# Attention, routed experts and an MLP on one Trainium2 core: the order of DVE and ACT work at the start of the last layer, two late weight splits cut in halves, and three row-turning points moved

### Which function is being tuned?

```
x = attention(q, k, v, tau)           # 32 heads, 576 x 64; scores under max - tau are dropped
x = x as (2304, 512)
e = argmax(x @ w_gate); x = gate * (max(x @ w1[e], 0) @ w2[e])     # 8 experts, F = 1024
h = x @ w_in                          # (2304, 512) @ (512, 2048)
g = h - tanh(h)
out = g @ w_out                       # (2304, 2048) @ (2048, 512)
```

### What was edited?

Four edits, all in the last layer:

1. DVE runs blocks 0 and 1 of group 0 ahead of the last item's `copy_y`; ACT runs `high_gT` of block 0 ahead of the last `store_rows`. For this `gT` becomes two tensors: `gT_even` on memory that chunks 0 and 1 of w_out have left, and `gT_odd` where `gT` lay. The first `high_gT` into `gT_odd` waits until the last item's `down` is done.
2. Chunks 2 and 3 of w_out are split in four halves of 1024 columns, after blocks 2, 4, 6 and 8, on both ACT and DVE; PE's waits on `w_out_ready` count accordingly.
3. `TURN_AT` is (7, 10, 13), in every group but the last.
4. `keep_tokens` follows it, from after block 7 to after block 6.

```diff
-    TURN_AT = (8, 10, 12)
+    TURN_AT = (7, 10, 13)
+    HALVES = 2
...
-        SPLIT_AFTER = {3: 2, 6: 3}
+        SPLIT_AFTER = {2: (2, 0), 4: (2, 1), 6: (3, 0), 8: (3, 1)}
+
+        def piece_of(q, half):
+
+            return (0, CHUNK) if half is None else (half * CHUNK // HALVES, CHUNK // HALVES)
+
+        def w_out_pieces(q, half):
+
+            return q + 1 if half is None else 2 + HALVES * (q - 2) + half + 1
...
# mlp_down, on PE
-                    pe.wait_ge(w_out_ready, b // BPC + 1)
+                    pe.wait_ge(w_out_ready, (1, 2, 4, 6)[b // BPC])
...
# DVE
-            def mlp_group(g):
+            def mlp_group(g, between_blocks=None):
                 for b in range(NB):
+                    if b == 2 and between_blocks is not None:
+                        copy_y(between_blocks)
                     subtract_tanh(g, b, None if g == 0 and b == 0 else block_back(g, b, 1))
                     if g == 0 and b in SPLIT_AFTER:
-                        low_w_out(SPLIT_AFTER[b])
+                        low_w_out(*SPLIT_AFTER[b])
...
             low_hT(t + 1)
-            copy_y(t + 1)
-
-            for g in range(NG):
+            mlp_group(0, between_blocks=t + 1)
+            for g in range(1, NG):
                 mlp_group(g)
...
# ACT, high_gT
                 act.wait_ge(g_ready, k + 1)
+                if k == 1:
+                    act.wait_ge(items_done, ITEMS + 1)
...
# ACT, mlp_group
                     tanh(g, b)
-                    if g == 0 and b == 1:
-                        store_rows(ITEMS - 1)
                     if b in TURN_AT and g + 1 < NG:
                         high_x2T(g + 1, TURN_AT.index(b))
                     if not (g == 0 and b == 0):
                         high_gT(*block_back(g, b, 1))
+                    if g == 0 and b == 1:
+                        store_rows(ITEMS - 1)
```

More of the change, by code:

```diff
@@ L114, in attention_moe_mlp @@
         rec = sb("rec", [P, UNITS])
-        x2T_odd = at_once([("x2T_odd", [P, 2, DC, GW], F32R)])[0]
+        x2T_odd, gT_even = at_once([("x2T_odd", [P, 2, DC, GW], F32R), ("gT_even", [P, 2, GW], F32R)])
         x_sb = sb("x_sb", [P, TILES, XW])
@@ L217, in attention_moe_mlp @@
         sb("h_sb_rest", [P, F - 2 * GW])
-        gT = sb("gT", [P, 2, 2, GW], F32R)
-        sb("hT_rest", [P, 2 * F - 4 * GW])
+        gT = (gT_even, sb("gT_odd", [P, 2, GW], F32R))
+        sb("hT_rest", [P, 2 * F - 2 * GW])
         h_sq = sb("h_sq", [P, 2, GW])
@@ L1097, in mlp_down @@
                         at = in_ring((E + 1) % 2, pw, b * DM)
[L1098 removed]
+                        mm = pe.matmul(out_bank(j), gT[b % 2][:, px, j * P:(j + 1) * P], ring[:, at:at + DM],
                                        start=(b == 0 and px + pw == 0), stop=(b == NB - 1 and px == 1))
@@ L1392, in low_gT, with low_w_out @@
                 dve.wait_ge(gT_high, NB * g + b + 1)
[L1393 to L1400, removed]
+                low_of(gT[b % 2][:, 1, :], poly[:, b % 2, :], gT[b % 2][:, 0, :]).then_inc(gT_ready, 1)
+            def low_w_out(q, half=None):
+                at, n = piece_of(q, half)
+                high = in_ring((E + 1) % 2, 0, q * CHUNK + at)
+                low = in_ring((E + 1) % 2, 1, q * CHUNK + at)
+                dve.wait_ge(w_out_high, w_out_pieces(q, half))
+                low_of(ring[:, low:low + n], raw_late[:, q, at:at + n], ring[:, high:high + n]).then_inc(w_out_ready, 1)
             def subtract_tanh(g, b, between=None):
@@ L1637, in high_x2T, with high_w_out @@
                 act.activation(x2T_of(g, 0, j), by_chunks(x2_bank(g, j)), ACT.Copy).then_inc(x2T_high, 1)
-            def high_w_out(q):
-                high = in_ring((E + 1) % 2, 0, q * CHUNK)
+            def high_w_out(q, half=None):
+                at, n = piece_of(q, half)
+                high = in_ring((E + 1) % 2, 0, q * CHUNK + at)
                 act.wait_ge(late_landed[q], 16 * loads_of(E + 1, q))
-                act.activation(ring[:, high:high + CHUNK], raw_late[:, q, :], ACT.Copy).then_inc(w_out_high, 1)
+                act.activation(ring[:, high:high + n], raw_late[:, q, at:at + n], ACT.Copy).then_inc(w_out_high, 1)
             def tanh(g, b):
@@ L1659, in high_gT @@
                         act.wait_ge(o_psum, GT * (earlier + 1))
-                act.activation(gT[:, b % 2, 0, :], poly[:, b % 2, :], ACT.Copy).then_inc(gT_high, 1)
+                act.activation(gT[b % 2][:, 0, :], poly[:, b % 2, :], ACT.Copy).then_inc(gT_high, 1)
             def copy_out(g):
@@ L1679, in mlp_group @@
                         high_gT(*block_back(g, b, 1))
+                    if g == 0 and b == 1:
+                        store_rows(ITEMS - 1)
                     if g == 0 and b in SPLIT_AFTER:
-                        high_w_out(SPLIT_AFTER[b])
+                        high_w_out(*SPLIT_AFTER[b])
             act.wait_ge(map_ready, 2)
```

### What does the profiler show before the change?

One profiled execution on the slowest core, in us unless ns is written; L12 is line 12 of the kernel. 1 busy time (PEld: TensorE's weight loads), 2 busy tenths in 40 slices (PEclk: granted clock), 3 DMA queues, 4 the chain that ended last, 5 costly groups with the idle time before them and its releaser, 6 DMA issues.

```text
span 1095.2 us, 18401 instructions
## 1 busy us (share of the span) xinstructions
PE 1046.0 (96%) x5908; PEld 870.1 (79%) x5909; DVE 674.7 (62%) x1378; ACT 469.6 (43%) x943; POOL 784.4 (72%) x793
## 2 busy tenths in 40 slices
PE   6999999999984999999999999999999999999997
PEld 5767777777662788888888888889989999999995
DVE  5777777777765132322224225987877878778774
ACT  5777777777753112222222223433333333333332
POOL 5788888666631776977899802878878788787885
PEclk9999999999997899999999999999999999999999
DMA  6453554533582554634564521010000100000000
GB/s 119 117 136 98 142 153 108 136 92 85 131 298 97 193 202 156 233 126 179 179 222 168 212 79 55 1 30 10 20 30 20 39 10 20 29 20 11 10 20 29
DMA packets 100295, 110.01 MB, mean 100 GB/s; under 512 B 64704, under 2 KB 64704, under 8 KB 99712
## 3 DMA queue, kind: packets, MB, share of 16 engines
q1 hardware_dynamic: 84752, 79.15, 24.6%
q10 hardware_dynamic: 12352, 19.73, 5.3%
q0 software_dynamic: 3120, 10.24, 2.5%
HBM read 68.01 MB, written 27.32 MB: 87 GB/s over the span
## 4 chain that ended last, share of the span: by engine, by line
PE 80%; POOL 5%; DVE 5%; issue 4%; ACT 3%; DMA 1%; SPq 0%; POOLq 0%; ACTq 0%; DVEq 0%
PE ps L1083 17%; PE ps L1098 16%; PE ps L1064 12%; PE ps L1042 11%; PE ps L906 7%; PE ps L885 6%; PE ps L871 5%; PE ps L1052 2%; PE ps L892 1%; POOL x_sorted L760 1%; PE ps L918 1%; POOL k_low L656 1%; ACT pT_b L1517 1%; PE ps L1031 1%; PE ps L1074 1%
## 5 line engine op out<-in xcount | busy, mean ns | idle before, releaser
L1098 PE MATMUL ps<-ring,gT 128*128 128x512 f32 x864 | 216.7, 395 | 2.9 <-DVE gT L1356 2.8
L1098 PEld LDWEIGHTS ps<-ring,gT 128*128 128x128 f32 x864 | 159.6, 188 | 33.9 <-DVE gT L1356 3.5
L800 POOL TENSOR_SCALAR x_sb<-h_sq 128x384 f32<-128x384 f32 x96 | 149.3, 1555 | 8.1
L1064 PE MATMUL ps<-ring,hT 128*128 x600 | 143.1, 394 | 1.0 <-DVE hT L1356 0.9
L1042 PE MATMUL ps<-ring,xT 128*128 x600 | 143.1, 394 | 0.9 <-DVE xT L1356 0.8
L609 POOL TENSOR_TENSOR ring<-x_sb,ring 128x2048 fp32r<-128x2048 f32 x30 | 138.1, 4603 | 2.5
L1167 DVE SCALAR_TENSOR_TENSOR probs<-ps,thresh,probs 128x576 f32<-128x576 f32 x144 | 115.6, 812 | 38.7 <-ACT probs L1498 25.3
L797 POOL TENSOR_SCALAR poly<-h_sq 128x384 f32<-128x384 f32 x96 | 59.3, 618 | 104.3 <-ACT h_sq L1649 94.5
L1042 PEld LDWEIGHTS ps<-ring,xT 128*128 128x128 f32 x600 | 111.2, 189 | 23.3 <-issue 1.5
L1064 PEld LDWEIGHTS ps<-ring,hT 128*128 128x128 f32 x600 | 110.8, 188 | 23.7 <-issue 1.5
L871 PE MATMUL ps<-k_hl,q_dup 128*128 128x288 f32 (+1 forms) x640 | 117.5, 314 | 4.4 <-issue 3.2
(11 more groups left out here) (179 smaller groups left out, 1591.6 us busy)
## 6 DMA issues: line engine op xcount, KB each, us to landing
x_sb<-in_moe_w_dram SPq DMA_DIRECT2D x26, 1024.0 KB, 6.1
q_dup<-q_dup SPq DMA_DIRECT2D x30, 288.0 KB, 3.7
x_sorted<-y_sb ACTq DMA_DIRECT2D x1, 6425.0 KB, 27.4
y_ranked<-y_sb ACTq DMA_DIRECT2D x25, 256.5 KB, 3.9
xs<-x_sorted ACTq DMA_DIRECT2D x22, 257.0 KB, 2.8
k_hl<-k_low SPq DMA_DIRECT2D x30, 160.0 KB, 2.4
v_in<-in_v_dram SPq DMA_DIRECT2D x32, 128.0 KB, 2.6
raw_early<-in_moe_w_dram SPq DMA_DIRECT2D x16, 256.0 KB, 3.1
```

Source lines behind the costliest of these rows:

```text
L800: pool.tensor_scalar(is_large[:, b, :], h_sq[:, b, :], T_SQ, None, ALU.is_ge).then_inc(large_ready, 1)
L1064: mm = pe.matmul(psO[:, 0, :], hT[:, px, c * P:(c + 1) * P], ring[:, bass.ds(lo + (pw * SLOT + DC * F + c * DM), DM)], start=(c == 0 and p ...
L1098: mm = pe.matmul(out_bank(j), gT[:, b % 2, px, j * P:(j + 1) * P], ring[:, at:at + DM], start=(b == 0 and px + pw == 0), stop=(b == NB - 1 ...
```

### How fast was the old version?

| | us |
|---|---|
| median of three runs | 1100.63 |
| the three runs | 1100.63, 1721.77, 1099.92 |
| the profiled execution, its own time | 1097.21 |
| its span, first to last instruction | 1095.2 |
| PE busy | 1046.0 (96%) |
| POOL, DVE, ACT busy | 784.4, 674.7, 469.6 |

### Faster or slower?

New time over old: 0.9947, so faster.

The changed kernel took 1093.12 us (median of 6 executions, 1090.66 to 1093.78) beside 1099.28 us for the kernel before (median of 6 executions). The ratio is 0.9947, with an interval of 0.9928 to 0.9967: 0.5% faster, so by the 2% bound no change. The forecast was 1096.3 us with a range of 1094.0 to 1100.5. One of the six executions of the kernel before took 1721.77 us and stands outside the ratio.

What follows compares the result with a forecast made beforehand. PE, busy 96%, was held up by late DVE work in the last layer's group 0: at most 4.76 us, less 0.47 remaining, gives 4.3. Taken from the 1100.63 us median: 1096.3 us, range 1094.0 to 1100.5.

Steps and rivals of the forecast that it cites:

- What bounds the kernel: Last layer, group 0: PE busy 96% of the span, DVE late for it; at most 4.76 us to win.
- The four waits: Group 0: PE idle 0.82, 0.89 and 0.52 us ahead of a down, 1.64 ahead of the second turning; 3.87 in all.
- The gain of 4.3 us: Group 0 of the last layer: 4.76 us lost today, less 0.47 expected to remain.
- The loss that was to remain: At down(6): gT ready at 707.6 against deadline 707.35, a 0.25 us stall, 0.47 with its restart.
- The span: Whole profiled execution: from 1095.2 to 1090.9 us.
- The time: Whole kernel: 1096.3 us, 0.4% faster, on the scale of the 1100.63 us median of the runs shown.
- Halves that wait four times: Split halves on DVE each wait anew for POOL, 2.01 us a half; gain 1.8, 1098.8 us; chance 0.17.
- the 0.28 us: Steady blocks: DVE's L1407 waits 0.28 us for POOL's L799, so a half would meet only its last 0.3 us.
- An early start that doesn't reach block 2: DVE's block 2 starts at 684.65, not 683.7, as copy and store come no earlier; 1098.2 us; chance 0.12.
- The last turning as the new wait: First up of groups 1 to 5 waits behind block 13's low_x2T; 5.0 us lost, 1101.3 us; chance 0.05.
- Runs that sit elsewhere: Whole executions: the change gains, but the median lies over 3 us off the sum, either side; chance 0.06.
- The port rule that was weighed: DVE and POOL lock a shared port pair per instruction; speaks against cutting, 2.01 us a half if each waits anew.

Runs made afterwards that it cites:

- pairs: Changed kernel with both halves of each chunk one behind the other, after blocks 3 and 6; window from group 0's up(2) to group 1's up(0) 59.75 us.
- early: Changed kernel keeping only blocks 0 and 1 ahead of the copy; whole splits, turnings at 8, 10, 12; window up(2) to next up(0) 61.43 us.
- turns: Changed kernel keeping only turnings at 7, 10, 13 and the earlier token copy; copy first, whole splits; window up(2) to next up(0) 60.80 us.

### Why was the prediction right or wrong, point by point?

**What bounds the kernel: right.** The four waits were all that this window had lost. 4.76 us was named as the most that group 0 could give, and 4.78 was measured.

**The gain of 4.3 us: 0.5 us too low in the window.** The loss that was to remain, 0.47 us at down(6), did not occur. A half took 1.42, 1.42, 1.40 and 1.41 us, as the 1.40 assumed. The steps from block to block were 4.63 instead of 4.69 where a half stands behind, and 4.99 instead of 5.08 for the one with the token copy; block 7 came 0.4 us before its forecast (706.12 - 0.76 = 705.4 against 705.8). And `gT` of block 6 was ready 1.42 after block 7's start and not 1.78, since L1416, moved 0.37 us further from the split by the token copy, took 0.55 us and not the 0.85 that the prediction carried over. It was there at 706.8 on the scale of before, for a deadline of 707.35; PE started `down(6)` at 708.09 - 0.76 = 707.33.

**The span: right for partly wrong reasons.** Forecast 1090.9, measured 1091.4 and 1090.5. In the first, 4.78 was won in the window, the seam came 0.76 later, and 0.24 was given back at the end: 3.78, which is 1095.2 - 1091.4.

**The time: wrong, and this is the step that failed.** The gain was subtracted from 1100.63 us, the median of three runs of which one was 1721.77, so in truth the higher of two. Over 24 executions the kernel before has its median at 1097.96. Of the 3.2 us between 1096.3 and 1093.12, 2.7 are this base: 1097.96 - 4.3 is 1093.7. With the gain as measured in the profiles (4.78 in the window less 0.24 at the end, 4.54) it is 1093.4, against 1093.17 and 1093.12 measured. The profiled execution with its 1097.21 stood nearer to the middle than the median did; from it the forecast would have been 1092.9, 0.2 below the result. The prediction saw the 3.4 us between the two and gave them a chance of 0.06 and no part in the range of the forecast, for which it used the 0.7 us between two runs. Two executions that happened to agree to 0.7 us said nothing on a scatter of 4 to 5 us.

**The rivals.** *Halves that wait four times*: the mechanism is real (`pairs`), but a half behind L1429 meets only the last 0.33 us of POOL's instruction, as the prediction argued from the 0.28 us; a half was 1.42 and not 2.01. *An early start that doesn't reach block 2*: block 2 came at 683.5 against 683.7 forecast and 684.65 before, so it did reach. The lead was spent on PE's own sooner deadlines, and of the later waits it took 0.1 to 0.2 us only. *The last turning as the new wait*: not seen; at 14 it shows in group 0 alone. *Runs that sit elsewhere*: this is what happened, by 3.2 us.

**The port rule that was weighed.** The Trainium skill, "SBUF — State Buffer", section "SBUF: two separate sides", has DVE and POOL exclude each other for a whole instruction, where DVE's has two SBUF inputs and POOL's reads SBUF. The halves and the pair agree with it to 0.1 us (1.09 after L808; 1.08 + 1.01 + 1.08 = 3.17). L1416 beside L809 does not agree, neither with 0.85 nor, at block 7, with 0.55.

### What carries over to other kernels?

When several short waits stand in a row, work out for each consumer the deadline and for each producer the whole schedule; a part of a change that removes two waits can lose time where the next thing in line is late already. Long side work on an engine that feeds PE is to be spread over different blocks, not only cut: here the cut alone brought nothing and the spreading 1.8 us. And the time from which a gain is subtracted needs its own range: take it from all executions shown, the profiled one too, and never from the gap between two that agree.

### What did the runs show of the hardware that was not expected?

A longer wait of PE's can cost more than its length. In the last layer the granted clock stayed at 1.00 behind waits of 0.5 to 1.66 us and the first `down` behind them took 2.3 us. Behind 2.51 and 2.55 us it took 3.62 and 3.80 us with a granted clock of 0.50 for about three us, and behind 4.05 us the first `up` took up to 4.21 instead of 2.27. But length alone does not tell: gaps of 2.06 us (`early`) and 3.27 us (`turns`) in earlier stages had no drop, and one of 3.19 us (`early`) had over six us of it. And a DVE instruction with two SBUF inputs that is cut in two can come out longer than the whole, 3.17 against 3.08 us, because a POOL instruction takes its turn in the cut.
